# The output projection of a gated block: plain fp32 matmuls in place of split products

**Profile.** How to read it: one execution, slowest core, us unless ns; L and a number is a source line. 1 busy time by engine, 2 the same in 40 slices (tenths; PEclk the granted TensorE clock), 3 DMA queues, 4 the chain that set the end, 5 groups by cost and what they waited for, 6 DMA issues and landing times.

```text
span 1394.8 us, 22598 instructions
## 1 busy us (share of the span) xinstructions
PE 1372.3 (98%) x9202; PEld 1238.9 (89%) x9202; DVE 496.8 (36%) x863; ACT 343.6 (25%) x673; POOL 133.2 (10%) x127
## 2 busy tenths in 40 slices
PE   6999999999999999999999999999999999999998
PEld 5899889889988988999899999998999999999987
DVE  7959247733934461121322121322121322121322
ACT  4433333333333452111221111221111221111221
POOL 3412111210221236000000000000000000000000
PEclk9999999999999999999999999999999999999999
DMA  8224302320320442020201020201020111020111
GB/s 302 60 69 123 114 1 87 114 75 12 127 84 19 174 156 93 1 68 1 76 16 46 1 68 1 68 23 47 1 68 0 54 37 46 0 69 0 46 46 46
DMA packets 35219, 85.16 MB, mean 61 GB/s; under 512 B 3504, under 2 KB 3632, under 8 KB 34352
## 3 DMA queue, kind: packets, MB, share of 16 engines
q1 hardware_dynamic: 32240, 74.25, 16.0%
q0 software_dynamic: 2880, 9.44, 1.7%
HBM read 64.80 MB, written 18.87 MB: 60 GB/s over the span
## 4 chain that ended last, share of the span: by engine, by line
PE 96%; DVE 1%; issue 1%; DMA 1%; POOL 0%; ACT 0%
PE ps L790 29%; PE ps L792 28%; PE ps L791 28%; PE ps L831 3%; PE ps L807 2%; PE ps L948 1%; PE ps L817 1%; PE ps L944 1%; PE ps L932 1%; PE ps L931 1%; PE ps L891 1%; PE ps L890 1%; PE ps L955 1%; POOL gt L448 0%; DMA xg<-x 0%
## 5 line engine op out<-in xcount | busy, mean ns | idle before, releaser
L765 DVE SCALAR_TENSOR_TENSOR hid_l<-ps,hid_h 128x384 fp32r<-128x384 f32 x192 | 107.0, 557 | 666.8 <-ACT hid_h L623 666.8
L623 ACT ACTIVATE hid_h<-ps 128x384 fp32r<-128x384 f32 x192 | 94.4, 492 | 704.9 <-PE ps L792 704.9
L790 PE MATMUL ps<-ug,c_h 128*128 128x384 f32 x768 | 258.8, 337 | 0.5 <-issue 0.5
L792 PE MATMUL ps<-ug,c_l 128*128 128x384 f32 x768 | 259.1, 337 | 0.0
L791 PE MATMUL ps<-ug,c_h 128*128 128x384 f32 x768 | 257.9, 336 | 0.0
L790 PE MATMUL ps<-c,hid_h 128*128 128x512 f32 x576 | 229.4, 398 | 0.0
L792 PE MATMUL ps<-c,hid_l 128*128 128x512 f32 x576 | 226.9, 394 | 0.0
L791 PE MATMUL ps<-c,hid_h 128*128 128x512 f32 x576 | 226.2, 393 | 0.0
L790 PEld LDWEIGHTS ps<-ug,c_h 128*128 128x128 f32 x768 | 144.3, 188 | 8.8 <-issue 0.9
L791 PEld LDWEIGHTS ps<-ug,c_h 128*128 128x128 f32 x768 | 144.2, 188 | 8.0
L792 PEld LDWEIGHTS ps<-ug,c_l 128*128 128x128 f32 x768 | 144.0, 188 | 0.0
(11 more groups left out here) (114 smaller groups left out, 1849.2 us busy)
## 6 DMA issues: line engine op xcount, KB each, us to landing
qk_in<-in_qkv SPq DMA_DIRECT2D x36, 512.0 KB, 4.1
zx_raw<-x SPq DMA_DIRECT2D x45, 256.0 KB, 2.7
xg<-x SPq DMA_DIRECT2D x14, 768.0 KB, 4.9
v_in<-in_qkv SPq DMA_DIRECT2D x36, 256.0 KB, 3.3
x<-y_sb POOLq DMA_DIRECT2D x36, 256.0 KB, 2.3
out<-o_sb SPq DMA_DIRECT2D x36, 256.0 KB, 2.2
c_raw<-in_w_c SPq DMA_DIRECT2D x8, 1024.0 KB, 6.6
wi_raw<-in_w_in SPq DMA_DIRECT2D x2, 1024.0 KB, 7.3
```

The source lines that it names most:

```text
L623: nc.scalar.activation(hid_h[:, f % 2], ps[:, f % 2, 0:GN], ACT.Relu).then_inc(hid_hi, 1)
L765: nc.vector.scalar_tensor_tensor(out=hid_l[:, f % 2], in0=ps[:, f % 2, 0:GN], scalar=0.0, in1=hid_h[:, f % 2], op0=ALU.max, op1=ALU.subtra ...
L790: nc.tensor.matmul(outs, lh, rh, start=first, stop=False)
L792: return nc.tensor.matmul(outs, ll, rh, start=False, stop=last)
```

**Starting point.**

| what | before |
|---|---|
| median of the runs | 1397.21 us |
| span of the profiled execution | 1394.8 us |
| TensorE matmul (PE), busy | 1372.3 us, 98% |
| TensorE weight load (PEld), busy | 1238.9 us, 89% |
| VectorE (DVE), busy | 496.8 us, 36% |
| ScalarE (ACT), busy | 343.6 us, 25% |
| GpSimd (POOL), busy | 133.2 us, 10% |
| PE's share of the chain that ended last | 96% |
| mean granted TensorE clock | 0.998 |

**Computes.**

```python
h = np.maximum(x @ w_in, 0.0)
u, v = (h[..., :d_ff // 2], h[..., d_ff // 2:])
v_n = (v - mu) / np.sqrt(var + 1e-06)
v_s = np.einsum('ts,bsd->btd', w_spatial, v_n) + b_spatial[None, :, None]
gated = u * v_s
x = gated @ w_out            # 4608 x 512 times 512 x 512, the output projection
```

**Change tried.** The step "y" issues one plain fp32 matmul for each 128 channels. ScalarE copies the gated values to an fp32 tile `vg_f` at the place of `vg_h`; VectorE's subtraction (its step "gate") and the semaphore it raised are gone, and those who waited for it wait for the copy. `w_out` stays as it was loaded, in `wo_raw`, and is not split in the first stage; a tile of its size keeps the other addresses as they were.

```diff
-           ("ws", LOW, ALL), ("ws", HIGH, ALL), ("ws", slice(KC, KC + 1), ALL), ("wo", LOW, ALL), ("wo", HIGH, ALL)]
-V_SPLIT, U_SPLIT, WS_SPLIT, WO_SPLIT = 2, 4, 7, 9
+           ("ws", LOW, ALL), ("ws", HIGH, ALL), ("ws", slice(KC, KC + 1), ALL)]
+V_SPLIT, U_SPLIT, WS_SPLIT = 2, 4, 7
...
-        wo_h = put("wo_h", [P, KC, DM], F32R)
-        wo_l = put("wo_l", [P, KC, DM], F32R)
+        wo_raw = put("wo_raw", [P, KC, DM], F32)
+        put("wo_space", [P, KC, DM], F32)
...
-        wo_raw = put("wo_raw", [P, KC, DM], F32, place["wo_l"])
+        vg_f = put("vg_f", [P, KC, TOK], F32, place["vg_h"])
...
-            sp.wait_ge(g_lo, NS * PAIRS)
+            sp.wait_ge(g_hi, NS * PAIRS)
...
-                if step == "normalise":
+                if step == "normalise" and a < len(WEIGHTS):
                     split_weight(a)
...
-                            last = nc.scalar.copy(vg_h[:, j % KC, c0:c0 + n], gt[:, j % 2, s0:s0 + n])
+                            last = nc.scalar.copy(vg_f[:, j % KC, c0:c0 + n], gt[:, j % 2, s0:s0 + n])
...
-                    elif step == "gate":
-                        b, c, j = a // KC, a % KC, a
-                        dve.wait_ge(g_hi, NS * i + j + 1)
-                        for s0, c0, n in batch_columns(b):
-                            last = nc.vector.tensor_tensor(vg_l[:, c, c0:c0 + n], gt[:, j % 2, s0:s0 + n], vg_h[:, c, c0:c0 + n],
-                                                           ALU.subtract)
-                        last.then_inc(g_lo, 1)
...
-                            pe.wait_ge(weights_ready, WO_SPLIT)
-                            pe.wait_ge(g_lo, NS * i + KC)
+                            pe.wait_ge(weights_landed[3], 16)
+                            pe.wait_ge(g_hi, NS * i + KC)
                         if t == KC:
-                            pe.wait_ge(g_lo, NS * (i + 1))
+                            pe.wait_ge(g_hi, NS * (i + 1))
...
-                            last = three(ps[:, y_bank(m, t)], vg_h[:, c, at], vg_l[:, c, at], wo_h[:, c], wo_l[:, c], c == 0, c == KC - 1)
+                            last = nc.tensor.matmul(ps[:, y_bank(m, t)], vg_f[:, c, at], wo_raw[:, c], start=c == 0, stop=c == KC - 1)
```

More of the change, by code:

```diff
@@ L261, in program @@
         wi_raw = put("wi_raw", [P, KC, 2 * DM], F32, place["wi_l"])
-        wo_raw = put("wo_raw", [P, KC, DM], F32, place["wo_l"])
+        vg_f = put("vg_f", [P, KC, TOK], F32, place["vg_h"])
         ws_raw = put("ws_raw", [P, KC + 1, S], F32, place["ws_l"])
-        weights = {"wi": (wi_h, wi_l, wi_raw), "ws": (ws_h, ws_l, ws_raw), "wo": (wo_h, wo_l, wo_raw)}
+        weights = {"wi": (wi_h, wi_l, wi_raw), "ws": (ws_h, ws_l, ws_raw)}
         c1_h = put("c1_h", [P, KC, DFF], F32R, place["wi_h"])
@@ L275, in program @@
         ug = put("ug", [P, 2, 2, KC, GN], F32R, end["xg"])
-        assert end["xg"] + 4 * 2 * KC * GN <= place["wo_h"]
+        assert end["xg"] + 4 * 2 * KC * GN <= place["wo_raw"]
         hid_h = put("hid_h", [P, 2, GN], F32R, end["ug"])
@@ L489, in round_weight @@
                 hi, _, raw = weights[name]
-                kind = [V_SPLIT, U_SPLIT, WS_SPLIT, WO_SPLIT].index(min(x for x in (V_SPLIT, U_SPLIT, WS_SPLIT, WO_SPLIT) if x > n))
+                kind = [V_SPLIT, U_SPLIT, WS_SPLIT].index(min(x for x in (V_SPLIT, U_SPLIT, WS_SPLIT) if x > n))
                 act.wait_ge(weights_landed[kind], 32 if name == "ws" else 16)
@@ L701, in run @@
                         if j >= 2:
-                            dve.wait_ge(g_lo, NS * i + j - 1)
+                            dve.wait_ge(g_hi, NS * i + j - 1)
                         bank = 2 * (j % 2)
```

**After the run.** The kernel now needs 1.6% more time.

The changed kernel takes 1419.24 us (median of four runs, 1418.79 to 1419.73) against 1397.27 us before (median of four runs too): 22.0 us slower, a ratio of 1.0158 with a 95% interval of 1.0143 to 1.0172.

A forecast was written before the change was run, and what follows sets the result against it. The prediction took TensorE to bound the kernel, busy for 98% of the span: 1397 us + 29 for the fp32 products - 1 for the removed work = 1425 us, between 1414 and 1433, with 0.93 for slower by over 0.2%.

The forecast's parts named there:

- TensorE bounds the kernel, so its time for the product is what counts: Whole kernel: PE busy 98% of the span, no idle before the output projection's first products; new product against three old.
- Two passes for a product: Output projection: one fp32 product is two passes over its columns, from the values step's 576 products showing 1152 records.
- 0.88 us for a product: Output projection: 2 x 512 columns at 0.86 ns, 0.20 us more than three fp32r matmuls at 0.68 us.
- the forecast 29 us: Output projections: time added over 144 fp32 products, each 0.20 us more than the old group of three.
- About 1 us back from the removed work: VectorE's subtractions, w_out's split, one hop before the first projection tile: PE waits only in small first-stage gaps, 1 us back.
- The way to end faster, a pass at the fp32r rate: Output projection: if values-step passes don't overlap, a product takes about 0.45 us, kernel 1364 us; chance of faster 0.05.

**Why the prediction was right, and where its sizes were off.**

**TensorE bounds the kernel, so its time for the product is what counts: right.** With the fp32 matmuls alone put into the old kernel, and all the other work left in place, it took 1421.7 us, 24.2 us more than the old kernel's 1397.5 us beside it. This is the main cause of the slowdown: an fp32 product of 512 columns holds TensorE for two passes of 0.429 us, 0.858 us, against 0.680 us for three fp32r matmuls, and there are 144 such products on an engine that is busy for 98% of the span. 144 x 0.178 = 25.6 us; the trace shows 24.6 us more PE time in the four projections, since the old groups just behind attention pieces ran a little slower than 0.680 us (eleven steps took 2.54 us there, and 2.49 us in a long run).

**Two passes for a product: right.** It was read from the count of records in the attention's fp32 step, and the new product shows 288 records for 144 products. The Trainium skill, FP8 and Floating Point Precision, section TensorE Precision Notes, says that true fp32 takes four passes through the array (high and low part of either operand with either of the other); the trace agrees with that as a sum, not as four passes: it has two records to a product, each of two cycles a column, together 3.8 times the 0.227 us of one fp32r matmul.

**0.88 us for a product: the step that was mis-sized.** It measured 0.858 us. The forecast took 0.86 ns a column from four transposes of 128 columns, which were read to hold TensorE for 0.44 us. That reading stands: ahead of an fp32 product in the changed kernel four transposes again take 0.44 us from the first one's start to the product's (405.01 to 405.45 us). But it is four short passes for 512 columns, each with some 0.002 us that don't go by columns (from products cut to 256 columns), and read to 0.01 us; one pass of 512 takes 0.429 us, 0.84 ns a column. 144 x 0.022 = 3.2 us of the forecast 29 us were too much, and about 1 us more because the old groups were priced at the 0.68 us of a long run.

**About 1 us back from the removed work: too little.** With the removal alone, the product still made of three fp32r matmuls, the kernel took 1394.3 us against 1397.5 us, 3.25 us less, with an interval of 1.7 to 4.3 us. Beside it, the trace of the kernel before shows some 2.3 us of TensorE waits that are gone with the removal: 0.98 us before a values step in the first stage, 0.92 us for a tile that VectorE had subtracted late, and 0.35 us for a load in the last pair:

```profile
62.80 1.15 PE L831 MATMUL ps<-pt_sb,v_in 64*64 64x64 f32 x32 [0.98 <-issue]
501.64 0.50 PE L931 MATMUL ps<-zx_h,lu 128*128 128x512 f32 x1 [0.92 <-DVE zx_l L735]
512.77 0.44 PE L944 MATMUL ps<-lv,z_sb 128*128 128x384 f32 x1 [0.35 <-DMA xg<-x]
```

The forecast looked for such gaps in the first stage alone. The rest of the 3.25 us was not located, and single traces can't settle it: with the same steps up to there, the second values step began at 20.07 us in the changed kernel and at 19.10 us in that kernel with each product cut into two of 256 columns.

So the runs support some 24 us for the product less 2 to 3 us for the removal, 21 to 22 us beside the 22.0 us measured; the forecast was 29 less 1. Both errors pointed the same way, to a slower kernel, so they did not cancel, and the result lies inside the stated range for the reason given and not by luck.

**The way to end faster, a pass at the fp32r rate: it fell.** Two fp32r matmuls for each product, with as many records and weight loads as the fp32 product has, took 1365 us (one run), near the 1364 us that was put down for that case. The fp32 passes of this product take twice as long. At their 0.83 ns a column the attention's 32 passes of 64 columns would take 1.7 us one after the other, and they took 1.07 us, so they should run partly at the same time (argued, not measured). That the time goes by columns, and is not a weight load that the passes fail to hide, was shown by cutting each product into two of 256 columns: 1419.9 us, with twice the weight loads, beside 1419.2 us for the changed kernel.

**What to carry to other kernels.**

On a kernel that TensorE bounds, fewer instructions and less work on the other engines are worth little in themselves (here 3 us of 1397): count passes times cycles a column. Here fp32 took four cycles a column in all and the three-term split in fp32r a little over three, so the split won, although it costs extra work on three other engines. Price a new shape from the longest existing run of the same type, by starts and not by durations, and keep what each pass pays once, whatever its length, out of the price per column. A sum of waits in a profile's row can hide the one that matters: look for the single gap, and whether it stands in every kernel that has the supposed cause and in none that lacks it.

**What the runs showed of the hardware that was not expected.**

VectorE's multiplication of two SBUF operands (128 x 512, fp32) took 0.69 us by itself and 2.50 us while GpSimd subtracted two SBUF tiles in 2.40 us; it ended half a microsecond behind GpSimd's instruction, as if it had waited for nearly all of it. In the kernel before, seven of the 36 such multiplications began beside a GpSimd subtraction; they took 2.5 to 2.9 us, and each ended 0.55 us behind it. The other 29 took 0.69 us. The Trainium skill, SBUF — State Buffer, section Who interferes with whom, says that a VectorE instruction with two SBUF inputs contends with a GpSimd one that reads SBUF, and that one of them blocks; the 2.50 us beside the 0.69 us agree. So moving work to an idle GpSimd can hold up VectorE, and here, through ScalarE, the bottleneck engine by about 1 us.

With products of 256 columns in place of 512, twice as many passes took the same time: an fp32 pass has almost no fixed price when passes follow each other, 0.002 us beside 0.213 us for 256 columns, with a weight load of 0.19 us hidden behind each.
